# The first gates' exponential and the VectorE operations on them moved one step later

### What does this kernel compute?

```python
# 1. delta rule over 768 steps, 4 x 8 heads of size 48
y[:, :, t] = einsum('bhd,bhde->bhe', q[:, :, t], state)
v_old = einsum('bhde,bhd->bhe', state, kt)
state = state + bt[..., None] * einsum('bhd,bhe->bhde', kt, vt - v_old)
# 2. routed feed-forward over the 3072 rows x that this gives
logits = xc @ w_gate; e_idx = argmax(logits, axis=1)
probs = exp(logits - logits.max(-1)); probs /= probs.sum(-1) + 1e-9
gate_w = probs[arange, e_idx]                 # = 1 / (sum of exp + 1e-9)
y[mask] = gate_w[mask] * (maximum(xc[mask] @ w1[e], 0) @ w2[e]); out = xc + y
# 3. dense feed-forward
return square(maximum(x @ w_in, 0)) @ w_out
```

### What was edited?

ScalarE's exponential of the first 20 pairs' logits is issued in step 24 in place of step 23, behind the copy of the first solve's result (`Z0`), and VectorE's sum, addition and reciprocal on them stand at the end of step 24 in place of the end of step 23. `gates_first(0)`, the maximum and the subtraction, stays in step 22. The store of these gates (`store_gates(0)`, step 24 on the queue's engine) stays where it is, and waits for them.

```diff
@@ -462,7 +462,7 @@
                 if post:
                     act.wait_ge(z0_full, i)
                     copy(act, Z0[:], by_heads(zb), z0_copied)
-                if i == PAIRS - 1:
+                if i == PAIRS:
                     exponents(0)
                 from_x(0)
                 from_u(0)
```

### What did one profiled run look like?

The page is one execution under the profiler, slowest core; times in us unless marked ns, Lnnn a source line. Parts: engine busy times, 40 slices in busy tenths (PEclk is TensorE's granted clock), DMA queues, the critical chain, the costliest instruction groups (busy, mean ns, idle before and its releaser), DMA issues.

```text
span 932.1 us, 27396 instructions
## 1 busy us (share of the span) xinstructions
PE 905.2 (97%) x11680; PEld 700.0 (75%) x11681; DVE 557.2 (60%) x1073; ACT 457.5 (49%) x815; POOL 331.3 (36%) x312
## 2 busy tenths in 40 slices
PE   8999999999999989989999999999999999999998
PEld 4788888888888887989999878955555555555554
DVE  5666777767777663475446577887354454444333
ACT  5666666666666663344554443464333333333332
POOL 5565576666666763455654600110010010000000
PEclk9999999999999996999999999999999999999999
DMA  8334333644343221255655540020020010200200
GB/s 257 99 105 134 109 103 119 177 119 131 120 122 106 78 65 31 44 195 202 238 176 222 187 157 1 1 69 1 1 68 1 16 53 1 69 1 1 68 1 34
DMA packets 39935, 85.76 MB, mean 92 GB/s; under 512 B 9774, under 2 KB 30300, under 8 KB 37520
## 3 DMA queue, kind: packets, MB, share of 16 engines
q1 hardware_dynamic: 36752, 78.81, 26.8%
q0 software_dynamic: 3072, 5.32, 1.7%
HBM read 67.68 MB, written 18.21 MB: 92 GB/s over the span
## 4 chain that ended last, share of the span: by engine, by line
PE 50%; DVE 3%; DMA 2%; issue 1%; ACT 1%; POOL 1%; POOLq 0%; DVEq 0%; SPq 0%
PE acc L1831 19%; PE h L1810 19%; PE h L1716 6%; PE acc L1730 5%; DMA raw<-wts 1%; PE t L1790 1%; DVE w_in_rest_a L1588 1%; POOL w_lo L1269 1%; DVE sqr L1670 0%; DMA rows_in<-x_rows 0%; PE t L1703 0%; DVE w_in_lo_a L1595 0%; ACT w_out_hi_a L1409 0%; DMA x_rows<-rows_out,scatter_ids 0%; DVE hl L1675 0%
## 5 line engine op out<-in xcount | busy, mean ns | idle before, releaser
L1670 DVE SCALAR_TENSOR_TENSOR sqr<-h,relu 128x512 f32<-128x512 f32 x96 | 66.3, 691 | 121.5 <-ACT relu L1430 121.1
L688 DVE TENSOR_TENSOR X<-bX,cst 128x512 f16<-128x512 f32 x120 | 82.7, 689 | 93.6 <-PE bX L847 88.9
L1430 ACT ACTIVATE relu<-h 128x512 f32<-128x512 f32 x96 | 57.3, 597 | 151.5 <-PE h L1810 151.2
L1336 POOL TENSOR_TENSOR rows_in<-rows_in,row_scale 128x1536 f32<-128x1536 f32 x5 | 13.7, 2748 | 266.2 <-DVE row_scale L1571 266.2
L1675 DVE TENSOR_TENSOR hl<-sqr,hh 128x512 f16<-128x512 f32 (+1 forms) x96 | 70.4, 734 | 51.8 <-ACT hh L1432 51.8
L1432 ACT ACTIVATE hh<-sqr 128x512 f16<-128x512 f32 (+1 forms) x96 | 60.5, 630 | 81.4 <-DVE sqr L1670 81.4
L406 ACT ACTIVATE T<-bX 128x512 f16<-128x512 f32 x96 | 57.1, 595 | 80.5 <-PE bX L864 80.2
L406 ACT ACTIVATE TT<-t 128x512 f16<-128x512 f32 x120 | 71.4, 595 | 0.6 <-PE t L868 0.6
L394 POOL TENSOR_TENSOR TT<-Br,near 128x512 f16<-128x512 f16 x48 | 59.8, 1247 | 28.8 <-PE zb L908 26.8
L387 POOL TENSOR_TENSOR Br<-BA,cst 128x512 f16<-128x512 f32 x48 | 60.9, 1268 | 21.2 <-DVE BA L702 21.2
L1352 ACT ACTIVATE w_hi<-raw 128x1024 fp32r<-128x1024 f32 x54 | 54.9, 1052 | 21.8 <-DMA raw<-wts 20.0
(11 more groups left out here) (233 smaller groups left out, 2474.9 us busy)
## 6 DMA issues: line engine op xcount, KB each, us to landing
raw<-wts SPq DMA_DIRECT2D x18, 1536.0 KB, 6.8
kq<-kqT SPq DMA_DIRECT2D x24, 448.0 KB, 4.1
R<-kv SPq DMA_DIRECT2D x24, 384.0 KB, 4.3
x_rows<-xs SPq DMA_DIRECT2D x48, 192.0 KB, 4.4
rows_in<-x_rows SPq DMA_DIRECT2D x8, 768.0 KB, 4.8
kn<-k_rows SPq DMA_DIRECT2D x24, 192.0 KB, 3.1
out<-rows_out SPq DMA_DIRECT2D x24, 192.0 KB, 1.9
raw_w<-first_w SPq DMA_DIRECT2D x24, 128.0 KB, 3.4
```

The costliest lines, as they stand in the source:

```text
L688: dve.tensor_tensor(of_blocks(X[:, lev], lev, 0), in_blocks(bX, lev), mask.unsqueeze(1).broadcast_to([P, H, *mask.shape[1:]]), ALU.mult).t ...
L1430: act.activation(relu[:, f % 2], hb[f % 2][:], ACT.Relu, scale=HIDDEN if t else 1.0).then_inc(m_relu, 1)
L1670: dve.scalar_tensor_tensor(out=sqr[:, f % 2], in0=hb[f % 2][:], scalar=0.0, in1=relu[:, f % 2], op0=ALU.max, op1=ALU.mult).then_inc(m_sqr, 1)
```

### How long did it take before?

| what | value |
|---|---|
| median of three runs | 934.59 us |
| the profiled execution's own time | 934.61 us |
| its span in the trace | 932.1 us |
| TensorE busy with matmuls | 905.2 us, 97% |
| VectorE, ScalarE, GpSimd busy | 60%, 49%, 36% |
| granted TensorE clock, mean of the span | 0.991 of full speed |
| VectorE on the first gates (L671, L673, L675), from 363.02 us on | 0.31, 0.18 and 0.28 us |
| 32 matmuls of L921 from 348.46 us on, and from 366.02 us on | 1.95 us, 1.14 us |
| last logits drained (L608) and last gather of rows before the next phase's weights | 374.22 us, from 388.31 us on |

### What was expected?

The prediction took the chain of the last two steps, through GpSimd's first gather, as the bound. Step 23's 6.2 us less 0.5 us for the later last routing gave 5.7 us net, to 929.0 us, range 927.3 to 931.8 us.

### What happened to the run time?

Change in run time: -0.53%.

The kernel after takes 928.21 us in the median of 14 runs (926.66 to 933.60), the kernel before 934.78 us in the 14 runs beside them (928.83 to 936.33). The ratio of the means is 0.9947, 95% interval 0.9928 to 0.9967: 4.95 us, with 3.1 and 6.7 us as bounds. The profiled executions take 928.14 us (span 926.4 us) and 934.61 us (span 932.1 us).

The account below looks back on a forecast made before the run.

Parts of the forecast that it names:

- ScalarE's copy T starts 1.54 us earlier: Step 23: T starts right behind Z0's copy, at 345.88 instead of 347.42 us; TensorE's gap shrinks from 2.24 to about 0.7 us.
- The smaller gap does not cost the clock: Step 23: a TensorE gap of about 0.7 us was expected not to bring the granted clock down.
- Step 23 gains 6.2 us: Step 23: earlier T and full clock together save 6.2 us; the step would take 13.9 us, near step 22's 14.2.
- 4.7 us by the clock: Step 23 at full speed: shorter large groups and small products, less waits that come in their place, save 4.7 us.
- The direct term: Step 23: T's start 1.54 us earlier, with the load and exponential taken out ahead of it.
- the four large groups: Step 23: four matmul groups like L921, each 0.81 us shorter at full clock, 3.2 us in all.
- the levels' small products: Step 23: small products on the chain, some 2 us shorter at full clock.
- the idle 1.83 us of the last step: Step 24: load and exponential, 1.62 us together, fit into ScalarE's idle 1.83 us before Ep.
- VectorE's three operations delay the last routing by 0.4 to 0.5 us: Step 24: about 0.8 us of operations before the last logits' drain, 0.37 us formerly idle, delay the routing 0.4 to 0.5 us.
- The gates' store: Step 24: store issued about 1.7 us later, still landing before the gather needs it.
- What is gained at the end of the delta rule reaches the end nearly whole: Last two steps: the chain's gain at 375 us passes through GpSimd's first gather, which gates the feed-forward's weight traffic.
- The strongest way to the other side: Step 23's clock falls anyway without Gram products, and step 24's load delays Ep and routing: 935.0 us; no separate chance given.

### Why was the prediction right?

The main cause of the gain is TensorE's clock. Before, ScalarE's table load and exponential, 1.6 us, stood ahead of a copy (T) that TensorE needed in step 23, the last inverse step; TensorE stood still for 2.24 us, the granted clock fell from 2.4 to 1.2 GHz behind that gap, and the step took 20.10 us. With the exponential one step later it took 12.51 us at full clock. With the exponential left where it was and nine idle-filling matmuls in TensorE's gap the step took 14.16 us and the kernel 929.61 us against 935.13 us: 5.94 us of the step's 7.59 us are the clock's, 1.65 us ScalarE's order itself. The mean clock of the single runs fits: 17 of 25 runs of the kernel before had 0.991 or less, 2 of 14 of the kernel after.

Point by point:

- **ScalarE's copy T starts 1.54 us earlier and TensorE's gap before the products on T shrinks to about 0.7 us.** T started 1.66 us earlier, the gap was 0.59 us. Right.
- **The smaller gap does not cost the clock.** The granted clock was 1.00 over the whole step. Right in the profiled execution; 2 of the 14 runs still had a mean clock of 0.992 and 0.991 and took 933.38 and 933.60 us, and where it fell in them is not known. The Trainium skill says in TensorE: Matmul & The Clock Gate, Part 1: The HAM clock gate, that the gate follows how busy TensorE has been of late, and that how many matmuls run at the low clock differs between runs of one kernel. The runs here agree and go further: whether the clock falls at all differs, as 17 of the 25 runs of the kernel before had a mean clock of 0.991 or less and 7 had 0.996 or more.
- **Step 23 gains 6.2 us, 1.5 us directly and 4.7 us by the clock.** It gained 7.59 us. The direct term was nearly exact (1.65 us); the clock's was too small, 5.94 us measured: it was summed from the four large groups and the levels' small products, and left out the logits' products (1.57 us before, 0.89 us after), the transposes (0.88 and 0.52 us) and the solve (0.83 and 0.56 us), together 1.3 us. That nearly closes the difference of 1.24 us.
- **The load and the exponential fit into the idle 1.83 us of the last step.** They did, with 0.17 us left. The Trainium skill gives in ScalarE: Activation LUTs, What ACT_TABLE_LOAD costs, about 1283 ns for the load and, with a drain of about 1380 ns, 2.66 us for the switch. The trace has 1.28 us for the load, and the exponential began 1.30 us after the load's start, right behind it: no drain shows, and with 2.66 us the switch would not have fitted.
- **VectorE's three operations delay the last routing by 0.4 to 0.5 us.** This step failed. The last logits were drained 0.29 us later, but the last ranking product began at the same distance from the step's start, 10.72 us against 10.73 us, as TensorE was behind other products in both.
- **The gates' store is issued about 1.7 us later and still lands before the gather needs it.** It was issued 1.68 us later after the step's start and landed 8.2 us later, at about 374.9 us, ahead of the gather at 381.07 us. Right.
- **What is gained at the end of the delta rule reaches the end nearly whole, by way of GpSimd's first gather.** This step failed too. Of 7.59 us in the step (7.88 us with 0.29 us from ahead of it), 7.24 us reached the first gather and 5.7 us the end. The 0.64 us before the gather lie behind the last placed ids, and the kernel with the gap filled, whose exponential and store had not moved, lost as much there (the gather 23.52 us after the step's start, against 22.83 us before and 23.47 us after). Nor was the gather the way on for the gain. Before, the chain that ended last did run through it and a load of weights to a product at 416.49 us; after, it ran through TensorE's own products, which do not wait for this gather, and began the next phase 7.89 us earlier. TensorE lost 1.16 us of that at the second expert, where it waited 2.27 us for VectorE and not 1.06 us. The clock of 0.72 behind this wait cost 1.8 us more (36 products in 6.07 us and not 4.26 us), which were hidden, as a wait of 1.42 us a little later in the execution before was gone. Near 530 us the clock fell once more (0.79 over 8.2 us): TensorE was 6.97 us ahead in front of this stretch and 5.71 us at its last product. In the execution before, both places ran at full clock.
- **Luck in the net.** The forecast of 5.7 us net and the 5.7 us between the spans (0.29 us of it from ahead of the step) agree because misses cancelled: the step gave more than forecast, VectorE's cost of 0.5 us did not come, and the next phase took some back. The longer wait at the second expert is not a consequence of the faster step: the three other kernels traced had it too (2.27, 2.41 and 2.21 us, with the gap filled, with the exponential put back, and with copies in its place), each with the clock down behind it, and two of them had the slow step. That VectorE's splits of weights take longer because they run beside GpSimd's is not tested, and why the execution before escaped is open.
- **The sum.** 5.7 us were forecast, to 929.0 us; the medians differ by 6.6 us, the ratio of the means says 4.95 us (3.1 to 6.7 us), and the time is 928.21 us, near the forecast.

The strongest way to the other side, that the clock falls in this step in any case because it has fewer matmuls, is refuted for the traced executions: it held at 1.00 with the gap shortened, and also with the gap filled. 21 of the 24 runs of these two kernels had a mean clock of 0.994 or more, too high for such a fall. With four plain copies (1.43 us) on ScalarE in place of the load and the exponential the gap was 1.91 us, the clock fell, the step took 19.91 us and the kernel 937.24 us, so neither the table load nor the exponential as such is the cause. With the exponential alone back in its old place the kernel took 936.83 us. That excludes only a larger share of VectorE's part in the gain (the interval reaches to 2.9 us), but in the trace before VectorE sat idle for 0.98 us right behind its three operations, so they held up nothing there.

### What carries over to other kernels?

Work of ScalarE that nobody waits for should not stand ahead of a copy that TensorE waits for; put it where ScalarE idles anyway, and compare its length with that idle time (here 1.62 us into 1.83 us). Where a wait of TensorE ends in a stretch with a lower granted clock, price the wait by the stretch behind it too: in the traced executions 1.65 us of delay cost 7.59 us. Matmuls on a free PSUM tile, to fill the gap, gave back the larger part of the step (5.94 us) without moving the work. A gain found in one stage can change on its way to the end; compare the same operations at several later places in both traces.

### What was not expected of the hardware?

The fall does not come in every run. Of 25 runs of the kernel before, 17 had a mean clock of 0.991 or less (933.76 to 940.06 us, median 935.91 us) and 7 had 0.996 or more (928.47 to 931.48 us, median 929.46 us). The kernel after has a median of 928.15 us over its 12 runs at 0.994 or more; against the 929.46 us that is 1.3 us, near the 1.65 us that ScalarE's order costs directly. So this change mostly alters how often the clock falls, and a pair of single runs may show little over 1 us, or the 7.8 us from 935.91 to 928.15.

The length of a gap alone does not decide it. Behind stand-stills of 1.91 and 2.24 us the clock fell in step 23 of the traced executions, and behind 2.21 to 2.41 us at the second expert in all four that had them. In the delta rule it fell behind a wait of 1.00 us (with the gap filled, at 237.30 us) and one of 1.41 us (with the exponential put back, at 237.98 us).

Further on, all five traces have the same wait of 2.04 us ahead of the same 30 matmuls. They took 7.06 us before and with the exponential put back and 7.07 us after, but 8.64 us with the gap filled and 8.66 us with copies. The kernel before and the one with the gap filled:

```profile
529.63 7.06 PE L1737 MATMUL h<-hh 128*128 128x512 f32 x30 [2.04 <-DVE w_lo L1485]
...
528.07 8.64 PE L1739 MATMUL h<-hh 128*128 128x512 f32 x30 [2.04 <-DVE w_lo L1487]
```

Right behind these matmuls TensorE has the same two waits in both main traces, 1.15 and 0.97 us before, 1.08 and 0.98 us after. Before, the granted clock over the 8.3 us from the first of them on was 1.00; after, it was 0.79 over 8.2 us:

```profile
536.70:545.00 8.30, 6.17 (x31) 4.81 (x32) 4.26 (x7) 2.90 (x5) 0.00 (x0) 1.00 0.80 292
...
529.80:538.00 8.20, 6.15 (x26) 5.12 (x27) 3.00 (x6) 2.28 (x4) 0.00 (x0) 0.79 0.78 297
```
